# Fewer products of zeros early on, the sixth half normalised by two engines, and its values ahead of the first up product

## The edit

The five calls of `keep_awake` go from 6, 4, 3, 6 and 5 products to 5, 3, 1, 4 and 2. For the sixth half GpSimd multiplies two heads and VectorE the other two; its transposition waits for both. GpSimd multiplies the fifth half ahead of its cast of weight piece 1 instead of behind it. The values of the sixth half stand ahead of the first up product instead of in its middle.

```diff
--- before.py
+++ after.py
@@ -31,7 +31,7 @@
     AHEAD = 4
     PARTS = 2 * NO
     POOL_HALVES = (0, 1, 3, 4, 5)
-    DVE_HALVES = (2,)
+    DVE_HALVES = (2, 5)
     COPIED_BY_ACT = ((0, 0), (1, 0), (2, 0), (4, 0), (5, 1))
     COPIED_BY_DVE = ((0, 1), (1, 1), (2, 1), (3, 1), (3, 0), (4, 1), (5, 0))
     NS = NT - 2
@@ -316,12 +316,16 @@
         def early_qk(j):
             return qkv[:, j] if j < 2 else plain_mem[:, 10624:10624 + PAIRS * QK].rearrange("p (u c) -> p u c", u=PAIRS)

-        def half_heads(j, half):
-            return p[:, j % 2, 4 * half:4 * half + 4, :]
-
-        def half_rec(j, half):
-            return rowrec[:, j % 2, 4 * half:4 * half + 4].rearrange("p (h o) -> p h o", o=1).to_broadcast(
-                [128, HEADS // 2, 128])
+        def heads_rec(j, heads):
+            return rowrec[:, j % 2, heads].rearrange("p (h o) -> p h o", o=1).to_broadcast(
+                [128, heads.stop - heads.start, 128])
+
+        def normalised(part, by_pool):
+
+            at = 4 * (part % 2)
+            if part < PARTS - 1:
+                return slice(at, at + 4)
+            return slice(at, at + 2) if by_pool else slice(at + 2, at + 4)

         def v_place(j):

@@ -575,7 +579,8 @@
             def early_normalise(part):
                 j, half = divmod(part, 2)
                 pool.wait_ge(e_rec, part + 1)
-                pool.tensor_tensor(half_heads(j, half), half_heads(j, half), half_rec(j, half),
+                heads = normalised(part, True)
+                pool.tensor_tensor(p[:, j % 2, heads, :], p[:, j % 2, heads, :], heads_rec(j, heads),
                                    ALU.mult).then_inc(e_p_pool, 1)

             def split_high(n):
@@ -615,8 +620,8 @@
             split_high(0)
             early_normalise(3)
             split_low(0)
+            early_normalise(4)
             split_high(1)
-            early_normalise(4)
             early_normalise(5)
             split_low(1)
             for n in range(2, BY_POOL):
@@ -784,7 +789,7 @@
                     pe.wait_ge(e_x_lo, part - 3)
                 if part in POOL_HALVES:
                     pe.wait_ge(e_p_pool, POOL_HALVES.index(part) + 1)
-                else:
+                if part in DVE_HALVES:
                     pe.wait_ge(e_p_dve, DVE_HALVES.index(part) + 1)
                 for n in range(2):
                     for h in range(2):
@@ -835,10 +840,10 @@
                     pe.matmul(bank[:, 0:128], zeros, zeros, start=True, stop=True)

             pe.wait_ge(edges, 1)
-            keep_awake(acc[3], 6)
+            keep_awake(acc[3], 5)
             for part in range(2):
                 early_scores(part)
-            keep_awake(acc[3], 4)
+            keep_awake(acc[3], 3)
             for part in range(2, PARTS - 1):
                 early_scores(part)
             pe.wait_ge(tables, 2)
@@ -848,22 +853,21 @@
             early_values(0)
             early_transposed(2)
             pe.wait_ge(e_max, 2 * HEADS)
-            keep_awake(hid[1], 3)
+            keep_awake(hid[1], 1)
             early_values(1)
             early_transposed(3)
             early_values(2)
-            keep_awake(acc[3], 6)
+            keep_awake(acc[3], 4)
             early_values(3)
             early_transposed(4)
-            keep_awake(acc[3], 5)
+            keep_awake(acc[3], 2)
             early_transposed(5)
             early_values(4)
+            early_values(5)
             pe.wait_ge(e_x_lo, 4)
             pe.wait_ge(*split_count(0))
             for dc in range(ND):
                 up_part(0, 0, dc, slice(0, 256))
-                if dc == 1:
-                    early_values(5)
             pe.wait_ge(e_x_lo, 6)
             for dc in range(ND):
                 mm = up_part(0, 0, dc, slice(256, TILE))
@@ -1257,7 +1261,8 @@

             def early_normalise(j, half):
                 dve.wait_ge(e_rec, 2 * j + half + 1)
-                dve.tensor_tensor(half_heads(j, half), half_heads(j, half), half_rec(j, half),
+                heads = normalised(2 * j + half, False)
+                dve.tensor_tensor(p[:, j % 2, heads, :], p[:, j % 2, heads, :], heads_rec(j, heads),
                                   ALU.mult).then_inc(e_p_dve, 1)

             def early_copy_pt(part, h):
@@ -1453,6 +1458,7 @@
             early_copy_pt(3, 0)
             early_x_low(0, 0)
             early_sums(2, 1)
+            early_normalise(2, 1)
             early_x_low(0, 1)
             early_x_low(1, 0)
             early_copy_pt(4, 1)
```

## The program it belongs to

```python
scores = np.where(mask, scale * q @ k.T, -1e9)       # mask: 0 <= i - j < 64
attn = exp(scores - max) ; attn /= attn.sum(-1) + 1e-09
x = attn @ v                                         # 2304 x 512
g = s * relu(x @ moe_w_in) ** 2 + b ; x = g @ moe_w_out          # 512 -> 2048 -> 512
h = x @ moe2_w_in ; out = (max(h, 0) + alpha * min(h, 0)) @ moe2_w_out
```

## Where the time went without the edit

| | before |
|---|---|
| median of 3 runs | 845.53 us |
| the profiled execution | 845.92 us |
| its span | 844.1 us |
| TensorE busy | 839.6 us (99%) |
| VectorE busy | 572.0 us (68%) |
| ScalarE busy | 339.3 us (40%) |
| GpSimd busy | 134.3 us (16%) |

### Its profile

One profiled execution on the slowest core, in us unless ns is written; L12 is line 12 of the kernel. 1 busy time (PEld: TensorE's weight loads), 2 busy tenths in 40 slices (PEclk: granted clock), 3 DMA queues, 4 the chain that ended last, 5 costly groups with the idle time before them and its releaser, 6 DMA issues.

```text
span 844.1 us, 14930 instructions
## 1 busy us (share of the span) xinstructions
PE 839.6 (99%) x5486; PEld 777.6 (92%) x5486; DVE 572.0 (68%) x1380; ACT 339.3 (40%) x840; POOL 134.3 (16%) x258
## 2 busy tenths in 40 slices
PE   9999999999999999999999999999999999999998
PEld 7999999999999999999999988888999898898997
DVE  6677577667667376676779676679665678665664
ACT  6666565565565344544445321224211123211111
POOL 6100000000000100422222222222222222222200
PEclk9999999999999999999999999999999999999999
DMA  6655358876454732888877865555844445644502
GB/s 236 240 167 159 107 198 291 292 227 236 145 181 135 235 106 75 277 272 267 269 212 224 247 202 150 140 139 137 251 121 119 119 116 146 163 124 100 127 12 75
DMA packets 81464, 148.58 MB, mean 176 GB/s; under 512 B 8432, under 2 KB 25584, under 8 KB 81392
## 3 DMA queue, kind: packets, MB, share of 16 engines
q1 hardware_dynamic: 49136, 88.89, 31.1%
q0 software_dynamic: 32256, 58.73, 27.1%
HBM read 107.23 MB, written 40.37 MB: 175 GB/s over the span
## 4 chain that ended last, share of the span: by engine, by line
PE 99%; DVE 0%; POOL 0%; issue 0%; DVEq 0%
PE hid L685 27%; PE hid L633 16%; PE acc L663 16%; PE acc L735 16%; PE acc L710 5%; PE bank_x L735 4%; PE bank_y L735 4%; PE bank_x L765 2%; PE bank_x L756 2%; PE bank_y L714 1%; PE bank_x L714 1%; PE acc L835 1%; PE bank_y L820 1%; PE bank_x L820 1%; PE bank_x L685 0%; PE bank_y L685 0%
## 5 line engine op out<-in xcount | busy, mean ns | idle before, releaser
L685 PE MATMUL hid<-split_mem 128*128 128x384 f32 x1302 | 257.2, 336 | 0.0
L685 PEld LDWEIGHTS hid<-split_mem 128*128 128x128 f32 x1302 | 228.0, 188 | 15.4 <-issue 1.1
L610 POOL DMA_DIRECT2D split_mem<-factors_scratch x224 | 118.4, 534 | 658.1 <-PE hid L685 342.9
L1387 DVE TENSOR_TENSOR plain_mem<-hid,plain_mem 128x384 f32<-128x384 f32 x217 | 118.2, 554 | 109.1 <-PE hid L685 109.0
L1008 ACT ACTIVATE split_mem<-plain_mem 128x384 fp32r<-128x384 f32 x128 | 67.3, 526 | 279.9 <-DVE plain_mem L1398 278.9
L735 PE MATMUL acc<-w_out,split_mem 128*128 128x512 f32 x576 | 148.3, 394 | 0.0
L633 PE MATMUL hid<-split_mem 128*128 128x384 f32 (+2 forms) x780 | 147.7, 338 | 0.0
L663 PE MATMUL acc<-split_mem,w_out 128*128 128x384 f32 x768 | 145.2, 337 | 0.0
L633 PEld LDWEIGHTS hid<-split_mem 128*128 128x128 f32 x780 | 133.5, 188 | 2.8 <-issue 2.4
L663 PEld LDWEIGHTS acc<-split_mem,w_out 128*128 128x128 f32 x768 | 133.1, 188 | 1.2 <-issue 0.2
L735 PEld LDWEIGHTS acc<-w_out,split_mem 128*128 128x128 f32 x576 | 106.8, 188 | 16.8
(11 more groups left out here) (127 smaller groups left out, 846.4 us busy)
## 6 DMA issues: line engine op xcount, KB each, us to landing
split_mem<-factors_scratch POOLq DMA_DIRECT2D x224, 256.0 KB, 3.2
factors_scratch<-plain_mem SPq DMA_DIRECT2D x88, 256.0 KB, 3.2
plain_mem<-in_qk SPq DMA_DIRECT2D x15, 640.0 KB, 5.3
plain_mem<-in_v SPq DMA_DIRECT2D x18, 512.0 KB, 4.4
plain_mem<-in_w_in_a SPq DMA_DIRECT2D x24, 256.0 KB, 3.2
factors_scratch<-split_mem SPq DMA_DIRECT2D x24, 256.0 KB, 3.5
plain_mem<-x_scratch SPq DMA_DIRECT2D x8, 768.0 KB, 7.2
out<-plain_mem SPq DMA_DIRECT2D x17, 256.0 KB, 2.9
```

What stands on the lines that cost most here:

```text
L610: pool.dma_start(ring[k % 2][:, n].rearrange("p w c -> p (w c)"), factors[(PER if w else 0) + c, PRODUCTS[n]]).then_inc(factor_cast[k % 2] ...
L685: mm = pe.matmul(product_bank(k, n)[:, 0:TILE], ring[k % 2][:, n, wi, cc * 128:(cc + 1) * 128], xc[n][:, xi, cc * TILE:(cc + 1) * TILE], s ...
L1387: dve.tensor_tensor(to, product_bank(k, made_by)[:, 0:TILE], of, ALU.add).then_inc(summed, 1)
```

## Timing with the edit

About level: a run takes 0.18% less time than it did.

The changed kernel takes 844.25 us (median of 18 executions, 843.83 to 845.15 us), the kernel before in the same series 845.69 us (18 executions, 845.31 to 846.26 us): 1.44 us less. The ratio is 0.9982, with a 95% interval of 0.9976 to 0.9988. The forecast was 844.9 us.

The account below looks back on a forecast made before the run. The prediction took TensorE to bound the kernel. An earlier transposition and first scores, less VectorE's added work, summed to 0.5 to 0.7 us less: 844.9 us, range 844.2 to 846.2 us.

Parts of the forecast that it names:

- Where the change acts: Whole kernel: TensorE is busy 839.6 of 844.1 us, so only an earlier start of its unbroken stream moves the end.
- The step at the transposition: Sixth half's transposition: starts near 17.85 us instead of 18.44 us, 0.6 us earlier.
- the fixed end of the reciprocals: Sixth half's reciprocals: taken as ready at 16.89 us, as in the profile before.
- The lengths of the divided multiplication: Sixth half: GpSimd's two heads some 0.52 us, VectorE's half of 0.69 us; VectorE's work takes back 0.1 to 0.2 us.
- The values ahead of the up product: Sixth half's values before the first up product: hide a 0.24 us wait but await their copies; counted as nothing.
- The first scores: First score products: may start 0.1 to 0.2 us earlier, bounded by their loads.
- The sum: Whole kernel: 0.5 to 0.7 us less, carried to the end by a TensorE-bound rest.
- The other side: TensorE's early passes: fewer zeros make its clock fall or rise later, about 847.5 us; slower by over 0.2%, chance 0.06.

## Looking back

### Why the prediction was half right: the mechanism held, two terms of its sum were too small

The main cause of the measured 1.44 us is that TensorE's unbroken stream of up and down products starts earlier, because two gates in front of the sixth half's transposition were opened together. One is the late products of zeros (the last three of the five calls), which stand in TensorE's queue. The other is the old normalisation: GpSimd's cast ahead of its multiplication of the fifth half, and the sixth half multiplied whole, make GpSimd's multiplications and VectorE's reciprocals late. Measured from the values of the second half, the transposition starts after 5.46 to 5.64 us in every kernel that has the long late zeros or the old normalisation, and after 4.98 or 4.99 us in the three that have neither. Putting the three late calls of zeros back alone made the kernel 0.74 us slower (844.99 against 844.25 us); putting the old normalisation back alone, 0.47 us; all 11 executions of either lie above the changed kernel's median. Shortening the zeros alone in the kernel before gained only 0.39 us, and the rest of the change with all 24 zeros only 0.37 us, no more than the place of the values brings. Which part of the new normalisation counts was not run apart; of the 0.65 us by which the old one holds the transposition longer (5.64 against 4.99 us), 0.56 us lie ahead of the sixth half's reciprocals, where the division cannot act and the order of GpSimd's work can. The second cause of the outcome is the place of the sixth half's values: ahead of the first up product they are worth 0.44 us in the traces.

**Where the change acts.** The prediction said that TensorE bounds the kernel and that only an earlier start of its stream counts, carried whole to the end. That held: behind the first down product the two profiles differ by less than 0.1 us in 816 us.

**The step at the transposition.** The prediction counted 0.6 us for it, from 18.44 to 17.85 us, with the reciprocals of the sixth half fixed at 16.89 us. This is the first term that was mis-sized: the profile has it at 17.11 us, 1.33 us earlier. The step that failed is the fixed end of the reciprocals: they end at 15.96 us, 0.93 us earlier. Behind them the gain is 0.40 us, less than the 0.6 us counted. Of the 0.93 us, 0.78 us is in the reciprocals of the fifth half already (15.15 to 14.37 us), as all work before them came earlier. The other 0.15 us is in the step from the fifth half's reciprocals to the sixth's, 1.56 us before and 1.41 us after. With the old normalisation put back that step took 1.97 us, since the earlier work then ran into GpSimd's multiplication behind its cast: the changed normalisation saved what the earlier start would have lost there. Part of the 0.78 us is chance: the profiled execution of before was 0.23 us above its median and that of the changed kernel 0.27 us below. Another part is the three products of zeros ahead of the second half's values: with them those values start 1.26 us behind the transposition before them, with one product 0.83 to 1.06 us. The prediction put nothing on these three, as most zeros stand where TensorE would otherwise wait.

**The lengths of the divided multiplication.** The prediction took half of a whole one: 0.52 us for GpSimd and 0.35 us for VectorE. The profile shows 0.80 and 0.57 us, and by their starts and lengths each engine waited for the other: VectorE's share starts at 15.99 us and ends 0.27 us behind GpSimd's cast (16.29 us), GpSimd's starts at 16.24 us and ends 0.48 us behind VectorE's (16.56 us). So GpSimd's share ended 1.08 us behind the reciprocals instead of the 0.71 us counted; the transposition followed 0.07 us behind it instead of about 0.2 us. Together the gain behind the reciprocals fell 0.2 us short. The prediction also let VectorE's share take back 0.1 to 0.2 us in its run of low parts and copies. The traces show nothing of that behind the transposition: from the fifth half's values to the first down product it is 8.15 us with the divided multiplication and 8.16 us with the old one.

**The values ahead of the up product.** The prediction counted nothing for them, as they would have to wait for their copies. This is the second term that was mis-sized, and it was worth 0.44 us: 8.15 or 8.16 us from the fifth half's values to the first down product in every kernel that has them ahead, 8.59 to 8.62 us in every kernel that has them in the middle. The copies were there just in time (the last ends at 18.22 us, the values start at 18.34 us), and the wait of 0.24 us went away: the last low part ends at 19.93 us, and the first product that needs it starts at 20.39 us. Putting them back in the middle cost 0.36 us of the median.

**The first scores.** The prediction gave 0.1 to 0.2 us for an earlier start. They did start 0.16 us earlier in the profile, but with the two early calls at 6 and 4 products again the kernel took 844.17 us, no more than the changed one. With the early calls short or long, TensorE's weight loads then wait three times for loads of queries and keys, 0.37 to 0.46 us each. That term was worth nothing that these runs can measure.

**The sum.** With 0.44 us for the values, about 0.5 us for the two gates (5.47 to 4.99 us) and 0.2 to 0.4 us for the three zeros ahead of the second half's values, the traces explain 1.1 to 1.3 us of the 1.44 us. The rest is within what the profiles of single executions and the intervals leave open.

**The other side.** The prediction's way to a slower end was a clock that falls or rises later with fewer zeros. The changed kernel's passes of zeros from 14.32 us on take 0.12 us each (0.97 us for eight), as they did before (1.42 us for twelve), so the clock did not fall in the pauses. The granted clock in the profile reads 1.00, the upper of the two levels (2.4 GHz), in both over the first 800 us.

### What to carry to other kernels

Products of zeros that fill a pause stand in the engine's queue like any other. Compare the moment when they end with the moment when the next real instruction is ready, and do so again after each speed-up of the work beside them: once that work is faster, the zeros are the gate. When two gates stand before one instruction, opening one alone shows little or nothing of what the pair is worth: in the traces the transposition started no earlier behind the second half's values (5.61 and 5.46 us, 5.47 us before) until both were open (4.99 us). And cutting a run of products can cost more than the wait that the profile shows (0.44 us against 0.24 us here).

### What the runs showed of the hardware

A tiny VectorE instruction with two SBUF inputs waited for GpSimd's multiplication. The sixth half's sum of 128x4 numbers took 0.17 to 0.18 us in the four kernels in which GpSimd's multiplication of the fifth half ended 0.15 or 0.16 us behind the sum's start. It took 0.23 us in the changed kernel with all 24 products of zeros, and 0.43, 0.72 and 0.73 us in the kernel before, with short zeros alone, and with the old normalisation; each time it ended within 0.03 us behind GpSimd's multiplication:

| | VectorE's sum ends | GpSimd's multiplication ends |
|---|---|---|
| before | 16.67 us | 16.65 us |
| short zeros alone | 16.20 us | 16.17 us |
| changed, old normalisation | 16.56 us | 16.55 us |
| changed, 24 zeros | 16.79 us | 16.77 us |

The Trainium skill, "SBUF — State Buffer", section "SBUF: two separate sides", says that VectorE and GpSimd share a pair of ports as an exclusive lock, also for a VectorE instruction with two SBUF inputs against a GpSimd one that reads SBUF, and that the loser fully blocks; these four pairs of ends agree.

TensorE's early passes took about twice the later ones, and how long that lasted differed from one execution to the next. The timeline has the second batch of zeros, first in the kernel with the old normalisation, then in that with the late zeros back, which have the same instructions on TensorE up to there:

```profile
5.62 1.27 PEld L840 LDWEIGHTS acc<-plain_mem 128*128 128x128 f32 x6 [0.33 <-issue]
```

```profile
5.48 0.74 PEld L840 LDWEIGHTS acc<-plain_mem 128*128 128x128 f32 x6 [0.28 <-issue]
```

Six passes took 0.21 us each in one and 0.12 us in the other. The first took 845.05 us, 0.33 us above its median; the second 844.82 us, 0.17 us below. So the head of one profile says less than it seems to: here two executions lie 0.53 us apart by the pace of these six passes alone. The granted clock in the profile reads 1.00 from the start, also where the kernel before takes 2.64 us for its first twelve passes (0.22 us each), and doesn't show this. The Trainium skill, "TensorE: Matmul & The Clock Gate", section "What's actually happening", says that the number of slow products at the start varies from run to run; the two rows agree.
